# Expert tile loop of a fused attention and mixture-of-experts kernel: the order of the gather, of the first turn of a hidden tile and of the second-layer weight transfers

**Trace summary.** How to read it: one execution, slowest core, us unless ns; L and a number is a source line. 1 busy time by engine, 2 the same in 40 slices (tenths; PEclk the granted TensorE clock), 3 DMA queues, 4 the chain that set the end, 5 groups by cost and what they waited for, 6 DMA issues and landing times.

```text
span 1003.2 us, 21675 instructions
## 1 busy us (share of the span) xinstructions
PE 967.4 (96%) x5550; PEld 825.3 (82%) x5551; DVE 471.7 (47%) x926; ACT 489.8 (49%) x765; POOL 292.0 (29%) x275
## 2 busy tenths in 40 slices
PE   9999999999999999999996999999989989999996
PEld 8889998998998989989875887887877777888885
DVE  3666532433433424446573333464478566433342
ACT  2237755555555555566623333454566555433341
POOL 4540000020100200200353343444464445434443
PEclk9999999999999999999998999999999999999999
DMA  8873440000000000143228455467588675445541
GB/s 302 288 230 126 161 165 1 1 32 1 1 31 0 0 31 0 37 184 126 85 38 271 95 120 114 105 190 184 133 271 281 194 176 134 101 114 116 119 96 35
DMA packets 128557, 117.61 MB, mean 117 GB/s; under 512 B 99565, under 2 KB 105069, under 8 KB 124400
## 3 DMA queue, kind: packets, MB, share of 16 engines
q1 hardware_dynamic: 105792, 88.52, 30.5%
q0 software_dynamic: 10912, 27.84, 9.6%
q10 hardware_dynamic: 11808, 0.68, 0.8%
HBM read 81.04 MB, written 20.37 MB: 101 GB/s over the span
## 4 chain that ended last, share of the span: by engine, by line
PE 83%; DMA 8%; issue 3%; DVE 2%; SPq 2%; POOL 1%; ACT 1%; POOLq 0%; ACTq 0%; DVEq 0%
PE bank L876 25%; PE bank L878 25%; PE bank L877 25%; DMA xg<-x_rows,meta_x 4%; DMA out<-ysb,rows_y 2%; PE bank L773 2%; PE bank L968 2%; PE bank L784 1%; DMA turned_h<-flat 1%; SPq L558 1%; POOL ysb L680 1%; PE bank L799 1%; DMA kbuf<-kN 1%; PE bank L926 1%; DMA prev<-out,rows_y 1%
## 5 line engine op out<-in xcount | busy, mean ns | idle before, releaser
L633 POOL DMA_INDIRECT lists<-rec,slot x36 | 35.7, 992 | 378.7 <-DVE slot L1612 369.5
L876 PE MATMUL bank<-ew,hT_hi 128*128 (+1 forms) x320 | 130.7, 408 | 9.0 <-DVE hT_lo L1938 9.0
L876 PE MATMUL bank<-ew,xgT_hi 128*128 (+1 forms) x328 | 129.9, 396 | 4.6 <-issue 3.6
L876 PE MATMUL bank<-xs_hi,mw 128*128 128x384 f32 x384 | 129.9, 338 | 0.0
L878 PE MATMUL bank<-xs_hi,mw 128*128 128x384 f32 x384 | 129.6, 337 | 0.0
L877 PE MATMUL bank<-xs_lo,mw 128*128 128x384 f32 x384 | 128.9, 336 | 0.0
L878 PE MATMUL bank<-ew,xgT_lo 128*128 (+1 forms) x328 | 127.9, 390 | 0.0
L877 PE MATMUL bank<-ew,xgT_hi 128*128 (+1 forms) x328 | 127.7, 389 | 0.0
L877 PE MATMUL bank<-ew,hT_hi 128*128 (+1 forms) x320 | 126.7, 396 | 0.0
L878 PE MATMUL bank<-ew,hT_lo 128*128 (+1 forms) x320 | 126.7, 396 | 0.0
L1933 DVE COPY joined<-turned_h 128x512 uint16<-128x512 uint16 x152 | 68.8, 533 | 112.7 <-PE bank L878 98.0
(11 more groups left out here) (242 smaller groups left out, 1739.1 us busy)
## 6 DMA issues: line engine op xcount, KB each, us to landing
raw<-w_ex SPq DMA_DIRECT2D x32, 1024.0 KB, 5.8
stage<-w_ff SPq DMA_DIRECT2D x16, 512.0 KB, 3.5
out<-blank SPq DMA_DIRECT2D x3, 1536.0 KB, 11.0
x_rows<-x2sb SPq DMA_DIRECT2D x6, 768.0 KB, 4.1
kbuf<-kN SPq DMA_DIRECT2D x16, 256.0 KB, 4.6
vbuf<-vN SPq DMA_DIRECT2D x16, 256.0 KB, 5.3
qbuf<-qT SPq DMA_DIRECT2D x15, 256.0 KB, 5.1
kTd<-kT SPq DMA_DIRECT2D x9, 256.0 KB, 6.8
```

The source lines that it names most:

```text
L633: pool.indirect_dma_start(out=lists[:, :], out_offset=bass.IndirectOffsetOnAxis(ap=slot[:, j, k:k + 1], axis=0), in_=rec[:, j, k, :], in_o ...
L876: pe.matmul(o, a_hi, b_hi, start=first, stop=False)
```

**Starting point.**

- time, median of 3 runs: 1004.8 us (1004.48 to 1006.12)
- the profiled execution: its own time: 1005.05 us
- its span in the trace: 1003.2 us
- mean granted TensorE clock: 0.992
- TensorE matmuls busy: 967.4 us (96%)
- TensorE weight loads busy: 825.3 us (82%)
- VectorE / ScalarE / GpSimd busy: 471.7 / 489.8 / 292.0 us
- chain that ended last: PE 83%, DMA 8%, issue 3%, DVE 2%

**Reference program.**

```python
def reference(q, k, v, moe_*, moe2_*):
    attn = _attn_ref(q, k, v)              # 4 x 8 heads x 576 x 64: masked, decayed scores times v
    x = attn.transpose(0, 2, 1, 3).reshape(2304, 512)
    x = _moe_ref(x, w_in, w_out)           # softplus(x @ w_in) @ w_out, 512 -> 2048 -> 512
    return _moe2_ref(x, ...)

def _moe2_ref(x, w_gate, w_noise, noise, w1, w2):   # 8 experts, 512 -> 1024 -> 512
    noisy = x @ w_gate + log1p(exp(x @ w_noise)) * noise
    top2, top2_w = two largest of each token, softmax over the two
    out = zeros((2304, 512))
    for e in range(8):
        for k in range(2):
            mask = top2[:, k] == e
            h = maximum(x[mask] @ w1[e], 0.0)
            out[mask] += top2_w[mask, k, None] * (h @ w2[e])
    return out
```

**Patch.** On SyncE, the first `turn_hidden(2)` stands ahead of the wait for `tab2_done`, for the fourth gathered tile (`got_x[1]`, 32) and of the reading of the words; second-layer weight transfers (`load_weights(..., 1)`) are issued one tile later, those at the start of the loop behind `turn_hidden(3)`. On GpSimd, the gather stands behind `send_rows` and ahead of `old_rows` of the same step, and is for the tile after the one it was for; a gather is put ahead of the loop for it. On ScalarE, the list rows for that gather are fetched earlier in the step, and in the last step the hidden halves `hE_hi` are copied ahead of `scale_output`. On VectorE, the `sem_inc` of `hid_joined` and one of the weight splits (`split_second(1, 0)`) stand earlier.

```diff
--- before.py
+++ after.py
@@ -540,13 +540,6 @@
                         alone(sp, w_lo_done[p], part_of(word, W_E, 3) * 2 + q + 3)
                         load_raw(part_of(word, W_NEXT, 3), p, q)
 
-            sp.wait_ge(tab2_done, 1)
-            alone(sp, got_x[1], 32)
-            words = [word_of(sp, g) for g in range(4)]
-            pair = entry(sp, T_PAIR, 0, PAIR_LOW, PAIR_HIGH)
-
-            prior = entry(sp, T_PRIOR, 0, PAIR_LOW - 1, PAIR_HIGH - 1)
-
             def turn_hidden(g):
 
                 for h in range(2):
@@ -560,23 +553,28 @@
 
             sp.wait_ge(x2_stored, 16 * NCH)
             turn_hidden(2)
+            sp.wait_ge(tab2_done, 1)
+            alone(sp, got_x[1], 32)
+            words = [word_of(sp, g) for g in range(4)]
+            pair = entry(sp, T_PAIR, 0, PAIR_LOW, PAIR_HIGH)
+
+            prior = entry(sp, T_PRIOR, 0, PAIR_LOW - 1, PAIR_HIGH - 1)
+
             load_weights(words[0], 0)
             load_weights(words[1], 0)
-            load_weights(words[0], 1)
             load_weights(words[2], 0)
-            load_weights(words[1], 1)
             turn_hidden(3)
             load_weights(words[3], 0)
-            load_weights(words[2], 1)
+            load_weights(words[0], 1)
+            load_weights(words[1], 1)
             with sp.Fori(1, prior) as i:
-                old, this = word_of(sp, 2 * i + 1), word_of(sp, 2 * i + 2)
                 turn_hidden(2 * i + 2)
-                load_weights(this, 0)
-                load_weights(old, 1)
-                old, this = this, word_of(sp, 2 * i + 3)
+                load_weights(word_of(sp, 2 * i + 2), 0)
+                load_weights(word_of(sp, 2 * i), 1)
                 turn_hidden(2 * i + 3)
-                load_weights(this, 0)
-                load_weights(old, 1)
+                load_weights(word_of(sp, 2 * i + 3), 0)
+                load_weights(word_of(sp, 2 * i + 1), 1)
+            load_weights(word_of(sp, 2 * pair - 2), 1)
             load_weights(word_of(sp, 2 * pair), 0)
 
             alone(sp, sent_y[0], pair * 16 + 16)
@@ -682,10 +680,10 @@
             def step(i, s, gather=True):
 
                 word = word_of(pool, 2 * i + s + 1)
-                if gather:
-                    gather_x(1 - s, i + s + 2, 2 * i + s + 2)
                 add_rows(i, s)
                 send_rows(s, y_done, 2 * i + s + 1)
+                if gather:
+                    gather_x(s, i + 3, 2 * i + s + 3)
                 old_rows(1 - s, i + s + 1, word)
 
             gather_x(0, 1, 0, LEAD_CHUNKS * TOK)
@@ -715,10 +713,11 @@
             pool.wait_ge(tab2_done, 1)
             old_rows(0, 2, word_of(pool, 2))
             pool.sem_inc(taken[1], 1)
+            gather_x(1, 3, 4)
             with pool.Fori(1, prior) as i:
                 for s in range(2):
                     step(i, s)
-            step(prior, 0)
+            step(prior, 0, False)
             step(prior, 1, False)
             with pool.If(entry(pool, T_TWO, 0, 0, 1)):
                 old_rows(1, pair + 1, word_of(pool, 2 * pair + 1))
@@ -1345,12 +1344,15 @@
                 nc.scalar.activation(ysb[:, s, :], y_ps[s], ACT.Copy, scale=rows_y[:, s, 1:2].bitcast(F32)
                                      ).then_inc(y_free, 1)
 
-            def step(i, s, last=False):
+            def step(i, s, gathered=False, last=False):
 
                 g = 2 * i + s
                 split_joined(g)
                 if not last:
                     flatten(g + 1, 0)
+                if not gathered:
+                    alone(act, got_x[s], i * 16 + 32)
+                    load_rows(meta_x, s, word_of(act, g + 4), ld_mx[s])
                 after = word_of(act, g + 1)
                 split_weights(after, 0)
                 split_tile(g + 2, s)
@@ -1360,8 +1362,8 @@
                     flatten(g + 1, 1)
                 split_weights(word_of(act, g), 1)
                 next_rows(i, s, after)
-                alone(act, got_x[s], i * 16 + 32)
-                load_rows(meta_x, s, word_of(act, g + 4), ld_mx[s])
+                if last:
+                    split_hidden(TURNED_FROM + 1, None, hE_hi)
                 scale_output(i, s)
 
             def split_second(p, q):
@@ -1424,19 +1426,16 @@
             with act.Fori(1, prior) as i:
                 step(i, 0)
                 step(i, 1)
-            step(prior, 0)
-            step(prior, 1, True)
+            step(prior, 0, True)
+            step(prior, 1, True, True)
 
             this, after = word_of(act, 2 * pair), word_of(act, 2 * pair + 1)
-            split_hidden(TURNED_FROM + 1, None, hE_hi)
             with act.If(entry(act, T_TWO, 0, 0, 1)):
                 split_weights(after, 0)
                 relu(2 * pair + 1, TURNED_FROM + 1)
                 split_weights(this, 1)
                 next_rows(pair, 0, after)
                 split_hidden(TURNED_FROM + 2, 2 * pair)
-            alone(act, ld_mx[0], pair * 16 + 32)
-            alone(act, ld_mx[1], pair * 16 + 32)
 
 
         @block.vector
@@ -1903,13 +1902,13 @@
 
             dve.wait_ge(x2_stored, 16 * NCH)
             dve.sem_inc(y_free, 1)
+            dve.sem_inc(hid_joined, 2 * TURNED_FROM)
             add_output(0, 0, False)
             split_hidden(1)
             split_second(0, 1)
+            split_second(1, 0)
             split_tile(3, 1)
             add_output(0, 1, False)
-            dve.sem_inc(hid_joined, 2 * TURNED_FROM)
-            split_second(1, 0)
             split_second(1, 1)
 
             def split_weights(word, p):
```

**Forecast.** Behind the feed-forward part TensorE was taken to bound the kernel, so only its gaps count: 8 + 2 + 9 + 2 + 2.5 = 23.5 us, less 1 us for gathers competing with the scatter; 1004.8 - 22.5 = 982.3 us, range 977.5 to 989.5 us.

**Outcome.** The edit cost 2.2% of the run time.

The changed kernel takes 1027.05 us (median of 4 runs, 1026.73 to 1029.94) against 1005.14 us for the kernel before in the same comparison: ratio 1.0224, 95% interval 1.0203 to 1.0244. The profiled execution has a span of 1025.3 us against 1003.2 us, at a mean granted clock of 0.984 against 0.992. TensorE is busy for 968.2 us, 0.8 us more than before: the change added waiting, not work.

A forecast was written before the change was run, and what follows sets the result against it.

The forecast's parts named there:

- spread over more tiles: Middle: second-layer weights over more tiles, booked beside the earlier gather in 9 of 10.1 us; no size of its own.
- The start: Turn of tile 3 behind fewer weight transfers: 8 of 9.0 us of TensorE's waits go, about 2 us more from clock.
- The gathers: Middle: gather issued some 5 us earlier, ahead of old rows; 9 of 10.1 us of waits go, about 2 us from clock.
- The end: Last tile: hidden halves copied ahead of scaling the output; the 3.0 us wait goes, at most half a us stays; 2.5 us.
- The way to a slower time that was named: Gather and scatter share engines, TensorE waits 0.9 us for output buffers at some 30 tiles: about 1009 us; slower 0.03.

**Why the prediction was wrong.**

It forecast 982.3 us and the kernel took 1027.05 us. The main cause is the second-layer weight transfers, issued one tile later: with them alone on the kernel before, that kernel went from 1003.85 to 1019.7 us, the gain at the start included, and with them alone undone the changed kernel went from 1027.05 to 1007.7 us. A second cost of 13.3 us came with the new order of GpSimd and ScalarE, which put back together brought the changed kernel to 1013.73 us. With both undone it took 994.3 us.

**Second-layer weights that "spread over more tiles" were booked as relief. This step failed.** It never asked when the transfer is needed. In the loop SyncE issues in order, and one tile later means behind the turn of one more hidden tile, which waits for ScalarE to flatten that tile. A few instructions later ScalarE splits weights, and where the next expert begins at once these are the ones that the transfer brings. With an expert of many tiles there is time between; in this input the middle experts are short (five of the 24 weight splits in the loop fall between 740 and 800 us, where TensorE turned only three tiles; the routing of the reference's default inputs gives experts of 1, 2, 2 and 3 tiles beside those of 5 to 13). There, twice, ScalarE flattens a tile, which frees SyncE to issue the transfer, and then stands 7.1 and 12.7 us until it has landed (a third wait, of 3.1 us, was for a transfer issued just ahead of such a turn). VectorE has to make the low half of the same weights ahead of joining the hidden tile, so it stands too (13.09 us in the longer case), and TensorE with it: two waits of up to 12.1 us, 23.8 us together, and a granted clock of 0.78 between 740 and 800 us, where it was 0.97 before. That the cost is mostly the time of issue and not the queue was tested: with the second-layer transfer ahead of the first-layer one at the same late place the kernel still took 1023.5 us.

**ScalarE's fetch of the list rows ahead of the weight split was not priced at all.** It came with the gather's move, as the gather reads these rows. On the kernel with only the changes at the start and at the end it costs 11.8 us (994.3 to 1006.15 us). Reading a word from the table and issuing a transfer take ScalarE about 1.6 us ahead of the weight split, and the high half of the next gathered tile stands behind that split; TensorE then waited 11.6 us for the low half made from it, in six waits. With only the semaphore wait in the early place the kernel took 996.55 us, so the wait is not the main cost. A second effect stands beside it: where the fetch is early, GpSimd's additions to the output rows take 1784 to 1820 ns in the mean (before: 1391 ns), and VectorE's copies that join the turned hidden tile take 549 ns with GpSimd's old order and 617 ns with the new one (before: 540 ns). With three quarters of the addition left out the kernel with both went from 1007.7 to 996.84 us, though TensorE's waits for the low half stayed at 11.6 us; this run also shortens GpSimd's own work, so it does not show the meeting of the two engines as the cause. How the 11.8 us divide between the effects was not settled.

**The start was right, a little high.** Forecast were 8 us of waits and 2 us of clock; in the trace the changed kernel was 10.3 us ahead at tile 6, and with this part alone the kernel took 995.7 against 1003.85 us, 8.1 us of the 10.

**The gathers: right about the row, wrong about the time.** Forecast were 9 us of waits and 2 us of clock from an earlier issue on GpSimd. The waits fell from 10.1 to 1.1 us. But TensorE had a new wait in the same loop, for the low half of the gathered tile (10.6 us), and GpSimd's order did not take the gather waits away by itself: with the order new, the transfers as before and ScalarE's fetch where it was before, TensorE still waited 7.6 us for gathers after 540 us in the trace. What GpSimd's new order costs or gives by itself stays open: without the early fetch it took 1001.6 us against 994.3 us, with runs from 995.9 to 1008.2 us; with the early fetch 1007.7 against 1006.15 us. In no pair was it faster.

**The end: the wait went, little of the time did.** Of the 2.5 us forecast, 0.2 us came between the traces before and after, and 1.4 us between the median times of the kernels with the start alone and with start and end, within the spread of either. TensorE's wait of 3.0 us is gone, but the last addition needs the old rows of its tile, and they can be fetched only when the tile ahead is scattered. That chain (scaling, addition, scatter, fetch) starts from the output of the tile ahead and is the longer one: VectorE waited 9.5 us for it.

**The way to a slower time that was named** (old rows late, output tiles backing up, some 0.9 us at each of some 30 tiles) was not the one, though its 1009 us lie on the same side. No wait of TensorE in the changed kernel ends with ScalarE emptying an output tile, and from tile 30 to tile 41 the changed kernel lost 2.2 us in all; the loss sits at few tiles, those that split weights.

The parts that helped, start and end alone, make 994.1 to 994.3 us, 0.9922 of the kernel before (0.9893 to 0.9952): some 9 us of the 22.5 us forecast. The rest is for the most part the 11 us of the gathers, which no run brought.

**What to carry to other kernels.**

Before a transfer is moved later in an in-order queue, find the shortest distance between its issue and its use over all the data, here the shortest expert, and look at what stands ahead of it in the queue: if that waits for the engine that needs the transfer, the whole transfer becomes a wait. An engine that is busy half of the time can still be the critical one for a few microseconds in each step: some 1.6 us of reading a word and issuing a transfer, ahead of a copy that TensorE was about to need, cost this kernel as much as waits would have. A removed wait is a gain only if no second chain ends just behind it; at the end of a kernel, follow both.

**What the runs showed of the hardware.**

VectorE's copies that join the turned hidden tile take 452 ns in the median before, and four in a row 1.48 us. In the changed kernel the four took 2.54 us at 793.64 us: the first, which began while GpSimd's addition ran, took 1.51 us, the others about 0.44 us. That addition had begun at 791.69 us, behind the start of VectorE's weight subtraction (791.43 us), and took 3.15 us, where the median is 1.38 us; the subtraction kept its 2.29 us. In the kernel before the addition at 569.85 us took 1.37 us, and the two subtractions of a hidden tile that VectorE began at 570.11 us took 2.25 us instead of the 1.37 us at 796.18 us of the changed kernel. In these three places it is the instruction that began second that stretched; spans of GpSimd are rough in this profile. The Trainium skill, GPSIMD Engine Reference, "Specifications", says that GpSimd shares its SBUF interfaces with VectorE, with contention for VectorE's instructions that run in a two-port performance mode or have two SBUF inputs. The two kinds of subtraction have two SBUF inputs; whether the copies run in such a mode no row shows. The run with a quarter of the addition agrees: mean 477 ns for the copies instead of 617 ns.
